# A fused attention and two-layer kernel: the attention steps put in front of both layers, the first layer in seven block products for eight

**Trace summary.** How to read it: one execution, slowest core, us unless ns; L and a number is a source line. 1 busy time by engine, 2 the same in 40 slices (tenths; PEclk the granted TensorE clock), 3 DMA queues, 4 the chain that set the end, 5 groups by cost and what they waited for, 6 DMA issues and landing times.

```text
span 950.7 us, 15274 instructions
## 1 busy us (share of the span) xinstructions
PE 938.6 (99%) x5240; PEld 851.0 (90%) x5240; DVE 637.8 (67%) x1155; ACT 469.7 (49%) x898; POOL 495.8 (52%) x402
## 2 busy tenths in 40 slices
PE   8989999999999999999999999999999999999998
PEld 7878888887888888878888888999999999999998
DVE  6876666857668655776865558775687665655555
ACT  4653345434444433543333238565766656565642
POOL 2444344635545455362322358867576866666551
PEclk9999999999999999999999999999999999999999
DMA  7621332243332222232122222213133222242211
GB/s 219 206 80 60 109 116 91 81 133 100 107 105 83 98 100 98 69 100 59 53 66 66 66 67 68 79 54 88 47 88 122 77 60 74 66 134 67 66 45 66
DMA packets 44688, 83.96 MB, mean 88 GB/s; under 512 B 5088, under 2 KB 7008, under 8 KB 44640
## 3 DMA queue, kind: packets, MB, share of 16 engines
q1 hardware_dynamic: 44128, 82.90, 28.9%
q10 hardware_dynamic: 512, 0.48, 0.2%
HBM read 78.64 MB, written 4.72 MB: 88 GB/s over the span
## 4 chain that ended last, share of the span: by engine, by line
PE 90%; DVE 4%; DMA 2%; issue 1%; SPq 1%; POOL 1%; ACT 1%; ACTq 0%; POOLq 0%; DVEq 0%
PE bank L628 81%; PE bank L543 3%; PE bank L567 3%; PE bank L555 1%; DMA raw_w<-weights 1%; PE bank L540 1%; PE bank L578 1%; DVE acc L1135 1%; POOL w_lo L410 1%; DMA k_sb<-kT 1%; DVE acc L1061 0%; DVE w_lo L1238 0%; PE bank L590 0%; DVE x_lo L1067 0%; PE bank L597 0%
## 5 line engine op out<-in xcount | busy, mean ns | idle before, releaser
L410 POOL TENSOR_TENSOR w_lo<-raw_w,w_hi 128x512 fp32r<-128x512 f32 x168 | 217.7, 1316 | 299.4 <-ACT w_hi L865 299.4
L628 PE MATMUL bank<-x_hi,w_hi 128*128 128x384 f32 (+3 forms) x816 | 293.2, 359 | 1.8 <-DVE u_sb L1223 1.3
L628 PE MATMUL bank<-x_hi,w_lo 128*128 128x384 f32 (+3 forms) x816 | 289.3, 355 | 0.0
L628 PE MATMUL bank<-x_lo,w_hi 128*128 128x384 f32 (+3 forms) x816 | 289.0, 354 | 0.0
L628 PEld LDWEIGHTS bank<-x_hi,w_hi 128*128 128x128 f32 x816 | 153.7, 188 | 17.5 <-DVE u_sb L1223 1.6
L628 PEld LDWEIGHTS bank<-x_hi,w_lo 128*128 128x128 f32 x816 | 153.6, 188 | 15.7
L628 PEld LDWEIGHTS bank<-x_lo,w_hi 128*128 128x128 f32 x816 | 153.8, 188 | 13.7
L1135 DVE TENSOR_TENSOR acc<-bank,acc 128x512 f32<-128x512 f32 (+1 forms) x220 | 131.0, 631 | 51.3 <-PE bank L628 51.2
L628 PE MATMUL bank<-w_hi,w2o_lo 128*128 128x384 f32 x384 | 128.3, 334 | 0.0
L628 PE MATMUL bank<-w_hi,w2o_hi 128*128 128x384 f32 x384 | 128.3, 334 | 0.0
L628 PE MATMUL bank<-w_lo,w2o_hi 128*128 128x384 f32 x384 | 128.3, 334 | 0.0
(11 more groups left out here) (80 smaller groups left out, 1384.8 us busy)
## 6 DMA issues: line engine op xcount, KB each, us to landing
raw_w<-weights SPq DMA_DIRECT2D x240, 256.0 KB, 2.8
q_sb<-qT SPq DMA_DIRECT2D x15, 288.0 KB, 3.1
k_sb<-kT SPq DMA_DIRECT2D x30, 144.0 KB, 4.2
v_sb<-v_local SPq DMA_DIRECT2D x8, 390.0 KB, 5.3
out<-acc SPq DMA_DIRECT2D x2, 1536.0 KB, 6.9
v_sb<-v_strided SPq DMA_DIRECT2D x8, 325.0 KB, 4.5
out<-acc SPq DMA_DIRECT2D x2, 384.0 KB, 2.5
out<-acc SPq DMA_DIRECT2D x4, 192.0 KB, 1.9
```

Source lines behind the costliest of these rows:

```text
L410: nc.gpsimd.tensor_tensor(lo, raw_w[:, i, :], hi.bitcast(F32), ALU.subtract).then_inc(w_split[i], 1)
L628: mm = nc.tensor.matmul(ps[:, 0:width], w[:, col:col + P], x, start=(first and p == 0), stop=(last and p == 2), skip_group_check=True)
```

**Old kernel.**

| | us |
|---|---|
| median of 3 runs | 951.38 |
| lowest, highest | 950.34, 952.76 |
| the profiled execution, time | 952.83 |
| its span | 950.7 |
| TensorE busy with matmuls | 938.6 (99%) |
| TensorE weight loads | 851.0 (90%) |
| VectorE busy | 637.8 (67%) |
| ScalarE busy | 469.7 (49%) |
| GpSimd busy | 495.8 (52%) |

**Computes.**

```python
B, H, S, D = 4, 8, 576, 64
# attention
scores = q @ k.T / sqrt(D)
mask_local = (rel >= 0) & (rel < 32)                                # heads 0..3
mask_strided = (rel >= 0) & (pos_k % 32 == pos_q % 32)              # heads 4..7
x = softmax(where(mask, scores, -1e9)) @ v                          # -> (2304, 512)
# first layer, d_ff = 1536
xn = x / sqrt(mean(x * x, -1) + 1e-6) * rms_g
g = xn @ w_gate
x = (g * (1 / (1 + exp(-g))) * (xn @ w_val)) @ w_out
# second layer, d_ff = 2048
h = x @ w_in
r = maximum(h, 0)
return (r * r) @ w_out2
```

**Modification.** All 48 attention steps run in front, and the last four drained ones between the first products of the first layer. The first layer then goes in 18 steps: three rounds of 768 tokens, six steps of 256 hidden features each. A step has the gate set (seven products), the value set (seven products) and the downs of the step before. The first round's token operands are split and combined beside the attention steps, those of the next round beside the steps of a round; the norm of the last batch falls into the first steps. The low parts on GpSimd go in pieces of 256 columns. Token operands have 12 slots of their own, and the weight buffers of the first layer are those of the second. The core of the diff (from TensorE's part on without the removed lines, which the kernel above shows):

```diff
-BLK = 512
-NBLK = -(-T // BLK)
-LAST = T - BLK * (NBLK - 1)
-EARLY = B - 1
-LATE = NBLK - EARLY
 PIECE = 512
 PARTS1 = FF1 // P
-PIECES1 = 3
 C2 = 2
 PARTS2 = FF2 // (C2 * P)
 PIECES2 = 4
...
+ROUNDS = ((1, 0), (1, 1), (1, 2), (2, 0), (2, 1), (2, 2))
+STEPS_OF = tuple(PARTS1 // 2 if layer == 1 else PARTS2 for layer, _ in ROUNDS)
+FIRST_STEP = tuple(sum(STEPS_OF[:r]) for r in range(len(ROUNDS) + 1))
+STEPS1, STEPS = FIRST_STEP[T // PAIR], FIRST_STEP[-1]
+ROUND_OF = tuple(r for r, steps in enumerate(STEPS_OF) for _ in range(steps))
+SETS1 = 2 * STEPS1
+SETS = SETS1 + STEPS - STEPS1
+FIRST_SET = tuple(2 * n if n <= STEPS1 else SETS1 + n - STEPS1 for n in FIRST_STEP)
...
+SLOTS_A, SLOTS_B = 10, 2
...
+HIDDEN_ORDER = {1: (3, 0, 1, 2), 2: (0, 3, 1, 2)}
 CREDIT = KC
-EARLY_BANKS, LATE_BANKS = 2, 4
+OUT_BANKS = 4
+NORM_STEP = 1
+PAD = 56
+HIGH_STEP = {22: B11, 24: B21, 35: B22, 39: T1, 42: T3, 46: T2, 48: T4}
+LOW_STEP = {23: ((B11, 0),), 24: ((B11, 1),), 25: ((B21, 0),), 26: ((B21, 1),), 36: ((B22, 0),), 37: ((B22, 1),),
+            40: ((T1, 0),), 41: ((T1, 1),), 46: ((T3, 0), (T3, 1)), 48: ((T2, 0), (T2, 1)), 49: ((T4, 0), (T4, 1))}
+TOKEN_STEP = {34: ((T1, 0),), 35: ((T1, 1),), 38: ((T3, 0),), 39: ((T3, 1),), 42: ((T2, 0),), 43: ((T2, 1),),
+              47: ((T4, 0), (T4, 1))}
+SET_STEP, SUMS_STEP, OUT_STEP = {14: 0, 26: 1}, {16: 0, 28: 1}, {18: 0, 30: 1}
+NARROW = 256
...
-PROLOGUE = GROUPS + R_READY
+ATTENTION = B * GROUPS
...
-        x_hi = sb("x_hi", [P, KC, T], F32R)
-        x_lo = sb("x_lo", [P, KC, T], F32R)
+        xa_hi = sb("xa_hi", [P, SLOTS_A, 2, TB], F32R)
+        xa_lo = sb("xa_lo", [P, SLOTS_A, 2, TB], F32R)
         raw_w = sb("raw_w", [P, PIECES2, PIECE])
-        w1_hi = sb("w1_hi", [P, 2, PIECES1, PIECE], F32R)
-        w1_lo = sb("w1_lo", [P, 2, PIECES1, PIECE], F32R)
+        w2_hi = sb("w2_hi", [P, 2, 14 * P], F32R)
+        w2_lo = sb("w2_lo", [P, 2, 14 * P], F32R)
+        s_raw = sb("s_raw", [P, 4, 2 * P])
...
+        up_ps = (banks[4], banks[2], banks[3], banks[7])
+        out_ps = (banks[6], banks[0], banks[1], banks[5])
...
+        def plain_pieces(m):
+            if m < SETS1:
+                return ((raw_w[:, 0, :], slice(0, 4 * P)), (raw_w[:, 1, 2 * P:], slice(4 * P, 6 * P)))
+            return ((raw_w[:, 0, :].rearrange("p (k c f) -> p k c f", k=2, c=2)[:, :, 0, :], slice(0, 2 * P)),
+                    (raw_w[:, 1, :], slice(2 * P, 6 * P)))
...
+            def load_set(m):
+                for i in range(2):
+                    if m:
+                        sp.wait_ge(w_split[i], m)
+                    piece = weights1[2 * (m // 2 % (PARTS1 // 2)) + i, m % 2] if m < SETS1 else weights2[(m - SETS1) % PARTS2, i]
+                    sp.dma_start(raw_w[:, i, :], piece).then_inc(w_in[i], 16)
+            def load_out(n, c):
+                if n:
+                    sp.wait_ge(w_split[2 + c], n)
+                piece = weights1[2 * (n % (PARTS1 // 2)) + c, 2] if n < STEPS1 else weights2[(n - STEPS1) % PARTS2, 2 + c]
+                sp.dma_start(raw_w[:, 2 + c, :], piece).then_inc(w_in[2 + c], 16)
+            load_set(0)
...
+            def low_parts(lo, raw, hi):
+                for first in range(0, lo.shape[1], NARROW):
+                    cols = slice(first, min(first + NARROW, lo.shape[1]))
+                    op = nc.gpsimd.tensor_tensor(lo[:, cols], raw[:, cols], hi[:, cols].bitcast(F32), ALU.subtract)
+                return op
...
+            for t in range(ATTENTION):
+                attention_step(*divmod(t, GROUPS))
+                if t in SET_STEP:
+                    low_in(SET_STEP[t])
+                if t in OUT_STEP:
+                    low_out(0, OUT_STEP[t])
+            squares_of(B - 1, 2)
+            squares_of(B - 1, 3)
+            for n in range(STEPS1):
+                low_in(2 * n + 2)
+                if n:
+                    low_out(n, 0)
+                if n + 1 < STEPS1:
+                    low_in(2 * n + 3)
+                if n:
+                    low_out(n, 1)
+            for n in range(STEPS1, STEPS):
+                if n + 1 < STEPS:
+                    low_in(gate_set(n + 1))
+                for c in range(C2):
+                    low_out(n, c)
...
             pe.wait_ge(zeroed, 2)
-            for t in range(PROLOGUE):
+            for t in range(ATTENTION):
...
+            def begin_set(m, r):
+                a, b, c, _ = up_ps
+                begins = m == FIRST_SET[r]
                 for i in range(2):
+                    pe.wait_ge(w_split[i], m + 1)
+                pe.wait_ge(s_split, m + 1)
                 if begins:
+                    pe.wait_ge(op_ready, 2 * (OPERANDS * r + OPERANDS - 2))
+                if m == 0:
+                    attention_step(B, 0, 2, True)
+                    pe.wait_ge(shifted, ATTENTION - 1)
+                elif m > SETS1:
+                    pe.wait_ge(bank_read, m - SETS1)
+                else:
+                    pe.wait_ge((hidden, gated_done)[m % 2], 4 * ((m - 1) // 2) + 2)
+                multiply(a, m, A11, r, B11, True, False)
+                if m == 0:
+                    attention_step(B, 1, 2, True)
+                    pe.wait_ge(shifted, ATTENTION)
+                else:
+                    pe.wait_ge(combined, COMBINED * m)
                 if begins:
+                    pe.wait_ge(op_ready, 2 * (OPERANDS * r + OPERANDS - 1))
+                multiply(b, m, S2, r, T2, True, True)
+                if m == 0:
+                    attention_step(B, 2, 2, True)
+                if m == 2 * NORM_STEP + 2:
+                    pe.wait_ge(spread_copied, 2 * B)
+                multiply(c, m, S3, r, T3, True, True)
+                if m == 0:
+                    attention_step(B, 3, 2, True)
+                    pe.wait_ge(xT_stored, ATTENTION)
+            def end_set(m, r):
+                a, b, _, d = up_ps
+                multiply(d, m, S1, r, T1, True, False)
+                pe.wait_ge(p1_copied, m + 1)
+                multiply(a, m, A12, r, B21, False, True)
+                pe.wait_ge(combined, COMBINED * m + U2)
+                if m == FIRST_SET[r]:
+                    pe.wait_ge(op_ready, 2 * OPERANDS * (r + 1))
+                multiply(b, m, A22, r, T4, True, True)
+                pe.wait_ge(combined, COMBINED * m + C22)
+                multiply(d, m, S4, r, B22, False, True)
+            def down2(n, j):
+                if j == 0:
+                    for c in range(C2):
+                        pe.wait_ge(w_split[2 + c], n + 1)
+                    pe.wait_ge(h2_ready, 4 * (n + 1))
+                for d in range(KC):
+                    pe.wait_ge(out_added, TILES2 * n + KC * j + d + 1)
+                    for c in range(C2):
+                        last = product(out_ps[d], w2o_hi[:, n % 2, c, :], w2o_lo[:, n % 2, c, :], d * P,
+                                       (h2_hi[:, n % 2, 2 * j + c, :], h2_lo[:, n % 2, 2 * j + c, :]), TB,
+                                       c == 0, c == C2 - 1)
+                    last.then_inc(out_done, 1)
+            begin_set(0, 0)
+            end_set(0, 0)
+            begin_set(1, 0)
+            sum_squares(B, out_ps[3])
+            end_set(1, 0)
+            for n in range(1, STEPS1):
+                r = ROUND_OF[n]
                 for j in range(2):
+                    begin_set(2 * n + j, r)
+                    end_set(2 * n + j, r)
+                if n == NORM_STEP:
+                    pe.wait_ge(ms_done, B)
+                down2(n - 1, 0)
+                if n == NORM_STEP:
+                    pe.wait_ge(combined, COMBINED * (2 * n + 2))
+                    for half in range(2):
+                        spread_half(B, half, up_ps[2 + half])
+                down2(n - 1, 1)
+            for n in range(STEPS1, STEPS):
+                r = ROUND_OF[n]
+                begin_set(gate_set(n), r)
+                end_set(gate_set(n), r)
+                for j in range(2):
+                    down2(n - 1, j)
...
+            def gated_step(n):
+                m = 2 * n
+                if n:
+                    copy_first(m)
+                    act.wait_ge(h2_ready, 4 * n)
+                for tile, which in ((3, C22), (0, None), (1, C21), (2, C12)):
+                    if which:
+                        act.wait_ge(combined, COMBINED * m + which)
+                        gate = gated[:, tile, :]
+                    else:
+                        act.wait_ge(product_done, PRODUCTS * m + P2)
+                        gate = up_ps[0][:, 0:TB]
+                    nc.scalar.activation(hid2[:, tile, :], gate, ACT.Tanh, scale=0.5).then_inc(tanh_done, 1)
+                next_operands(n, True)
+                copy_first(m + 1)
+                high_in(m + 2)
+                high_sums(m + 2)
+                if n:
+                    high_out(n, 0)
+                next_operands(n, False)
+                for i, tile in enumerate(HIDDEN_ORDER[1]):
```

(212 more changed lines are left out.)

672 lines of the change are left out of this document (170 added, 502 removed).

**Effect.** Change in run time: +0.73%.

The kernel after the change takes 958.38 us (median of 6 runs, 955.73 to 961.23), the kernel before 951.78 us on the same chip: ratio 1.0073, 95% interval 1.0059 to 1.0086. It is slower, by little but clear of the noise. The profiled execution took 955.73 us over a span of 953.9 us, at a mean granted clock of 0.983.

The account below looks back on a forecast made before the run. TensorE was taken to bound the kernel. From 951 us: minus 106 (first layer), plus 60 (attention steps), 12 (VectorE in front), 5 (tail), 6 (waits), giving 928 us, range 912 to 948.

Parts of the forecast that it names:

- The first layer in seven products for eight gains 106 us: First layer on TensorE: 18 steps of 132 matmuls take 411 us if nothing waits, 106 us off the 517 us stretch.
- 25 more attention steps at 2.4 us, and 12 us for VectorE: Front: 25 attention steps come back at about 2.4 us each, costing 60 us, plus 12 us for VectorE's work there.
- GpSimd's work in the front: Front: no term given; GpSimd's work was estimated only for the first layer, some 19 us of a 22.8 us step.
- 5 us for the tail of the last batch: Last batch's drained attention steps, squares and spread: claimed to cost 5 us on TensorE.
- 6 us for waits in the steady first layer: First layer: VectorE and GpSimd stay under TensorE, but close; 6 us added for waits at step and round borders.
- The strongest way to slower: First layer: GpSimd and VectorE stretch each other, weight chain sets 26 us steps, front 10 us longer; 990 us; slower 0.10.
- the slightly low price of a matmul: First layer: each 384-column matmul priced at 0.173 us, from the second layer's 579 in 100 us, for 2376 matmuls.

**Why the prediction was wrong.**

The prediction was 928 us, faster, range 912 to 948. The kernel took 958.38 us against 951.78 us, slower by 0.6 to 0.9%. What decided the sign is the front, the stretch ahead of the first dense product. With the first two weight sets prepared three attention steps later and nothing else changed, the kernel took 942.35 us, 0.9% faster than before. The main cause of the slower time is that GpSimd, which works in order, was given weight work ahead of the squares that the norm of a batch needs: TensorE stood still for 11.4 us in two waits, and ran at 1.2 GHz for some 5 to 7 us behind each. Even without that loss the gain is 9 us where 23 were forecast; the other 14 us are in the terms below.

Point by point:

- *The first layer in seven products for eight gains 106 us.* The mechanism was right, the term too large. The sum took 60.3 to 577.0 us as the first layer alone. But the first set of the second layer already ran inside that stretch, from 568.4 to 575.7 us in the trace before, and was then counted again: 7.3 us. By the span the dense part gained 78.5 us. Its first and last matmul (384 columns wide, where the first layer's are 512 or 256), with the first layer's next down behind them:

```profile
568.38 0.33 PE L628 MATMUL bank<-x_hi,w_hi 128*128 128x384 f32 x1
...
575.51 0.33 PE L628 MATMUL bank<-x_hi,w_lo 128*128 128x384 f32 x1
575.68 0.28 PE L628 MATMUL bank<-h_hi,w_hi 128*128 128x256 f32 x1
```

- *25 more attention steps at 2.4 us, and 12 us for VectorE: the first dense matmul at 132 us.* It came at 142.0 us. With the weight jobs moved it came at 128.6 us, so this estimate was sound as far as VectorE goes, 3.7 us too high. Computing the low parts of the first round's operands twice, 9.9 us of VectorE work, made the kernel 12.7 us slower: VectorE does pace the front.
- *GpSimd's work in the front: not in the sum.* This is the step that failed. The prediction asked how much GpSimd works, and only for the first layer; what it does in front, and in which order, was put at nothing without a reason. The front had room for the weight jobs (GpSimd 8.2 busy of 20 us from 40 to 60 us), but their place in its queue put the last squares of two batches behind them. It cost 16.0 us (958.38 - 942.35). Throwaway matmuls in the two holes kept the clock at 2.4 GHz and gave back 3.9 us, so about a quarter is clock and the rest, by subtraction, is standing still.
- *5 us for the tail of the last batch.* Before the first downs (the products with the second weights) stand four sets of seven products, 168 matmuls, 29.1 us at 0.173 us. They took 43.2 us, 14 us more: 6.2 us of waits, 3.0 us of leftover attention matmuls and the sum of squares, and by estimate the other 5 us in matmuls at a lowered clock (0.50 from 170 to 175 us). The first step has no downs of a step before behind it under which the other engines could finish, so the first set of the second step waits for them: 2.2 us for ScalarE, where the copy of a product stands behind a table load, a root and 2 us of high parts of weights, and 2.9 us for VectorE, which is still at low parts and the norm. Moving some of VectorE's work one set later gave no gain (960.92 us), nor did it on top of the moved weight jobs (944.57 against 942.35 us): the wait for VectorE moved with it and grew to 5.2 us. That the missing 9 us belong to the stretch without downs is read from the trace; what would remove them was not tried, another order on ScalarE included.
- *6 us for waits in the steady first layer.* From the first downs at 185.2 us to the last at 950.3 us there are 4368 matmuls. At the pace of the second layer before, which from its first to its last downs took 0.1738 us a matmul (2073 in 360.3 us), they need 759 us and took 765 us. This term was right in size, though those 6 us are spread over both layers.
- *The strongest way to slower, GpSimd and VectorE stretching each other to 990 us.* It did not happen in this kernel: the steady steps hold. But with GpSimd's low parts in whole operations instead of pieces of 256 columns the kernel took 992.41 us. There VectorE's operations grew longer while GpSimd itself was less busy (80 against 92 of 100 us). So VectorE held up by GpSimd was a real danger, and the pieces keep it away, though GpSimd is busier with them. That the time lies near the 990 us of the forecast is chance: there the weight chain was to take over the step, and here GpSimd stood idle for 44 of 200 us, waiting for ScalarE's high parts.

The account in spans: 927.7 was forecast (950.7 less 23) and 953.9 came, 26.2 us more. 13.4 are the two holes, 9.1 the sets ahead of the first downs, 7.3 the set counted twice, 1.9 the slightly low price of a matmul (0.173 where 0.1738 was measured, for 2376 matmuls); less 3.7 for the front, which without holes is shorter than forecast. That sums to 28.0, so 1.8 us are not placed.

The Trainium skill, SBUF — State Buffer, section "Who interferes with whom", says that a VectorE instruction with two SBUF inputs contends with a GpSimd instruction that reads SBUF, and calls the port pair that the two engines share an exclusive lock. The traces agree in the main: the product of two SBUF tiles took 0.90 us beside pieces of 256 columns and 1.54 us beside whole ones, and 0.54 us with one input in PSUM. Over the five largest groups with two SBUF inputs the mean was 0.74 and 1.00 us; one of the five went the other way, from 0.81 to 0.59 us, and why was not looked into.

**What to carry to other kernels.**

When work moves to an engine that has room, look up what stands behind it in that engine's queue and who waits for that; the busy share does not show it. Count what a stretch holds before it is replaced as a whole: the next stage may already have begun in it. Where the operations of a busy engine get longer beside those of a helper, as VectorE's did here beside GpSimd's, try shorter operations on the helper, even if they cost it more in total.

**What was not expected of the hardware.**

The granted clock fell after shorter waits than the two holes. From 125 to 130 us TensorE worked 3.02 of 5 us, and its longest wait was 1.5 us, yet the clock was lowered right behind it:

```profile
125.00:130.00 5.00, 3.02 (x21) 1.00 0.02 5
130.00:135.00 5.00, 5.00 (x31) 0.66 0.21 62
```

VectorE's tiny operations of 96x6 in the norm took 0.16 to 0.17 us each while GpSimd was idle (55.5 to 56.2 us) and 0.64 to 0.65 us beside GpSimd's low parts of 0.7 us (169.4 to 171.4 us). So a small operation can lose about 0.5 us to the neighbour, more than its own length:

```profile
55.66 0.16 DVE L960 TENSOR_TENSOR rinv_ms<-rinv_sq,ms 96x6 f32<-96x6 f32 x1
...
169.37 0.65 DVE L960 TENSOR_TENSOR rinv_ms<-rinv_sq,ms 96x6 f32<-96x6 f32 x1
```
